# A fused retention and two-layer feed-forward kernel: the first layer's second product by seven half-block products per tile, its gated values through a ring of four places

## The chip, the cores and the metric

The kernel runs on one core of a Trainium2 chip. The metric is the device time of one execution in microseconds (us). Three timed runs of the kernel before gave 877.8, 878.68 and 886.17 us; their median is 878.68 us.

## The reference, cut to what matters

Everything is float32. A retention step (4 batches, 8 heads, 576 tokens, head size 64) gives `x` of 2304 tokens by 512 features, and two feed-forward layers follow:

```python
def _moe_ref(x, w_gate, w_val, w_out, rms_g):     # w_gate, w_val: 512 x 1536, w_out: 1536 x 512
    rms = np.sqrt(np.mean(x * x, axis=-1, keepdims=True) + 1e-06)
    xn = x / rms * rms_g
    g = xn @ w_gate
    silu = g * (1.0 / (1.0 + np.exp(-g)))
    val = xn @ w_val
    return (silu * val @ w_out)                   # the product that is changed

def _moe2_ref(x, w_in, w_out):                    # w_in: 512 x 2048, w_out: 2048 x 512
    h = x @ w_in
    g = np.where(h >= 1, h, np.where(h <= -1, 0.0, (h + 1) ** 2 / 4))
    return (g @ w_out)
```

## The kernel before, in words

The 2304 tokens are cut into four tiles of 576, and a tile into two halves of 288. The order of the work is written out by hand: each engine has one program, and semaphores join them.

**Precision.** Every float32 operand of a matmul is split into a high and a low part. ScalarE (ACT) copies the raw values to the rounded high part; VectorE (DVE) or GpSimd (POOL) then subtracts high from raw, which gives the low part. Each product is three matmuls: high times high, high times low, low times high. Below, "high" of something is its ACT copy and "low" its subtraction.

**Seven products.** The first product of each layer takes 2 by 2 blocks of weights (A11, A12, A21, A22) and of tokens (B11, B12, B21, B22) in the seven-product form of Strassen and Winograd: sums S1 to S4 of weight blocks and T1 to T4 of token blocks, then seven products in the order A11·B11, S1·T1, A12·B21, S2·T2, S4·B22, S3·T3, A22·T4. The results go into four pairs of PSUM banks (`INTO`: X, Q, Y, X, Q, X, R). ACT copies X or Q out between products (`copy`), DVE joins them (`c11`, `c12`, `c22_c21`). A step `g` is one such set for a unit of weights and a tile of tokens. Layer one has 24 steps (`GB`), layer two 16. DVE makes the sums (`unit_sums`, `tile_sums`), and the low parts are shared: POOL those of the weights (`unit`) and of B11, B21 and B22 of tiles 0 to 5 (`tile`), DVE those of T1 to T4.

**The gated values.** After each step of layer one ACT takes silu of the gate half, DVE multiplies (`gated`), and SP stores 576 KB to `a_scratch` (`store_a`).

**The second product of layer one** is plain. Eight half tiles (`ht`) of 288 tokens are loaded whole (1728 KB, `load_a`) into one of four places `av`, split by `a_hi` (ACT) and `a_lo` (DVE) in four pieces of 864 values per partition, and multiplied by twelve weight blocks `wo` in `chain_y`: 4 output blocks by 12 by 3 = 144 matmuls of 128 by 288 for each half tile. `y_out` copies results to `yr`, on ACT and DVE by turns. The `wo` blocks are split in steps 17 to 22, one 512 value block at a time (`wo_hi`, `wo_lo`).

**Into layer two.** `yr` tiles 4 and 5 (the program counts the tokens of layer two as tiles 4 to 7) are summed and split into `xc` during half tiles 5 to 7, well before PE comes to step `GB`; so are the weights of the first unit of layer two (`unit(2 * UB)`, loaded by `load_unit` after half tile 3). PE waits for these in `combined`.

Of the kernel before, what the change touches and what calls it, by code (L numbers as in the profile page):

```python
# [41 lines left out]
NHT = 2 * NT  # L42
# [7 lines left out]
A11, S1, A12, S2, S4, S3, A22 = range(7)  # L50
B11, T1, B21, T2, B22, T3, T4 = range(7)
# [20 lines left out]
HT_SLOT = (2, 0, 1, 2, 0, 3, 1, 3)  # L72
# [42 lines left out]
def build(nc, qT, kT, ktok, vtok, qdec, mask, kdec, cdec, rmsg, wB, wC, out):  # L115
    with ExitStack() as ctx:
        base = (nc.sbuf_base + 31) // 32 * 32

        def place(name, shape, offset, dt=F32):
            n = 4  # L120
            for s in shape:
# [15 lines left out]

        z_xc2 = z_w + RING * 4096
# [24 lines left out]
        yr = [place(f"yr{i}", [KB, SEQ], z_w + WU + i % 3 * KB * SEQ * 4) for i in range(NT)]  # L163
# [6 lines left out]
        wo_at = [z_x + i * 4096 for i in range(4)] + [z_rest + i * 4096 for i in range(7)] + [z_wo11]  # L170
        wo = [place(f"wo{f}", [2, 512], wo_at[f], F32R) for f in range(FB)]
        wo_raw = {0: place("wo_r0", [4, 2, 512], z_x), 4: place("wo_r4", [7, 2, 512], z_rest),
                  11: place("wo_r11", [1, 2, 512], z_wo11)}
        ht_at = (z_xc, z_xc + 2 * XC - 2 * FB * HALF * 4, z_w, z_x + 16384)
        av = [place(f"av{i}", [2, FB, HALF], ht_at[i], F32R) for i in range(4)]
        av_raw = [place(f"av_r{i}", [2, FB, HALF], ht_at[i]) for i in range(4)]
# [77 lines left out]
        d_wo = {f: sem(f"d_wo{f}") for f in wo_raw}  # L254
        d_wq = [sem(f"d_wq{r}") for r in range(NGRP)]
        d_as = [sem(f"d_as{i}") for i in range(2)]
        d_al = [sem(f"d_al{i}") for i in range(4)]
# [92 lines left out]
        def copied(g, n):  # L350
            return (copies if g < GB else copies2)[n]

# [53 lines left out]
        def _(sp):  # L406
# [54 lines left out]
            def load_wo(f, n):  # L461
                src = wB.rearrange("(f k) p c -> p f k c", k=3)[:, f:f + n, 2, :]
                sp.dma_start(wo_raw[f][:, 0:n, 1, :], src).then_inc(d_wo[f], 16)

            def load_a(ht):
                i = HT_SLOT[ht]
                sp.wait_ge(d_as[(ht // 2) % 2], 16 * UB * (ht // 4 + 1))
                sp.dma_start(av_raw[i][:, 1, :, :], a_s[:, :, ht * HALF:(ht + 1) * HALF]).then_inc(d_al[i], 16)

            for g in range(GB):  # L470
# [9 lines left out]
                if g == 2 * UB + 4:  # L480

                    sp.wait_ge(s_xh, 7 * NT)
                    sp.wait_ge(s_xlp, 3 * NT)
                    sp.wait_ge(s_xld, 4 * NT)
                    load_wo(0, 4)
                    load_wo(4, 7)
                    load_wo(11, 1)
                if g == GB - 2:

                    sp.wait_ge(s_p, 7 * (GB - 2))  # L490
                    load_a(0)
                if g == GB - 1:
                    sp.wait_ge(s_p, 7 * (GB - 1))
                    load_a(1)
                if g:
                    store_a(g - 1)
            store_a(GB - 1)

            sp.wait_ge(s_p, 7 * GB)
            load_a(2)  # L500
            for ht in range(NHT):
                if ht == 3:

# [127 lines left out]
        def _(pe):  # L631
# [1297 lines left out]
```

## Time and profile before

| what | number |
|---|---|
| median of three timed runs | 878.68 us |
| profiled execution, span from first to last instruction | 879.4 us |
| PE busy | 869.1 us, 99% |
| DVE, ACT, POOL busy | 66%, 53%, 22% |
| granted TensorE clock | full in all 40 slices |

PE is TensorE's matmuls, PEld its weight loads. A matmul's own time in the profile (some 295 ns) overlaps its neighbours; what counts is the distance between starts. In the timeline a row has the start, the time, engine and line, the operation, output and inputs, the shape and the count; a bracket says how long the engine was idle before it and who released it. The chain of waits follows the end of the program back to what released each step.

### The profile page before, as it was taken

To read this page: it belongs to the slowest core of one execution; us is meant where nothing else is said; L and a number is where in the kernel's file an instruction comes from. 1 tells how busy PE (TensorE), PEld (TensorE's weight loads), DVE (VectorE), ACT (ScalarE), POOL (GpSimd) and SP (SyncE) were. 2 spreads that over 40 slices of the span, in tenths; PEclk is the share of its full clock that TensorE was granted. 3 is DMA by queue.
4 is the path that set the end of the run, shared out by engine and by line. 5 is a ranking of instruction groups with operands and counts; after the bars stand their busy time and mean duration, and the time that the engine had idled before them with its cause. 6 is when DMAs were issued, how large, how long until landed. Compare 5 with 4: busy or idle time off the path is not lost.

```text
span 879.4 us, 18034 instructions
## 1 busy us (share of the span) xinstructions
PE 869.1 (99%) x7476; PEld 847.5 (96%) x7476; DVE 584.3 (66%) x847; ACT 466.0 (53%) x745; POOL 191.0 (22%) x132
## 2 busy tenths in 40 slices
PE   8998999999999999999999999999999999999998
PEld 6888999999999999999999999999999989999998
DVE  5597966477954554623254656867676989888884
ACT  4566654445654555521142257877778955434331
POOL 1235263446764665000052200000000000000000
PEclk9999999999999999999999999999999999999999
DMA  9993232233336335424302004243435674444442
GB/s 265 249 252 83 76 102 96 95 95 98 102 102 238 110 102 183 168 82 165 109 18 81 1 1 156 108 144 121 130 136 197 231 219 130 134 121 137 128 121 72
DMA packets 107328, 113.48 MB, mean 129 GB/s; under 512 B 6640, under 2 KB 82480, under 8 KB 107248
## 3 DMA queue, kind: packets, MB, share of 16 engines
q1 hardware_dynamic: 107248, 112.33, 40.9%
q8 instruction: 60, 0.98, 0.5%
q14 instruction: 20, 0.16, 0.1%
HBM read 74.55 MB, written 37.75 MB: 128 GB/s over the span
## 4 chain that ended last, share of the span: by engine, by line
PE 95%; DMA 2%; SPq 1%; DVE 1%; issue 0%; ACT 0%; DVEq 0%; ACTq 0%
PE pair L750 17%; PE pair L752 17%; PE pair L751 17%; PE pair L853 6%; PE pair L855 6%; PE pair L854 6%; PE pair L915 5%; PE pair L914 5%; PE pair L913 5%; PE pair L885 2%; PE pair L883 2%; PE pair L884 2%; PE pair L694 1%; PE pair L705 1%; PE pair L642 1%; DMA a_kt<-ktok 1%
## 5 line engine op out<-in xcount | busy, mean ns | idle before, releaser
L750 PE MATMUL pair<-xc,wc 128*128 128x288 f32 x672 | 199.7, 297 | 0.2
L751 PE MATMUL pair<-xc,wc 128*128 128x288 f32 x672 | 198.5, 295 | 0.0
L752 PE MATMUL pair<-xc,wc 128*128 128x288 f32 x672 | 197.9, 294 | 0.0
L1050 ACT ACTIVATE cp<-pair 128x576 f32<-128x576 f32 x160 | 103.5, 647 | 154.9 <-PE pair L752 150.0
L1823 POOL TENSOR_TENSOR wc<-wt,wc 128x512 fp32r<-128x512 f32 x78 | 114.4, 1490 | 104.3 <-ACT wc L980 70.2
L750 PE MATMUL pair<-xc,wr 128*128 128x288 f32 x448 | 132.9, 297 | 0.1
L751 PE MATMUL pair<-xc,wr 128*128 128x288 f32 x448 | 132.4, 295 | 0.0
L752 PE MATMUL pair<-xc,wr 128*128 128x288 f32 x448 | 131.9, 295 | 0.0
L750 PEld LDWEIGHTS pair<-xc,wc 128*128 128x128 f32 x672 | 126.0, 188 | 1.1 <-issue 0.9
L752 PEld LDWEIGHTS pair<-xc,wc 128*128 128x128 f32 x672 | 126.7, 189 | 0.0
L751 PEld LDWEIGHTS pair<-xc,wc 128*128 128x128 f32 x672 | 126.2, 188 | 0.0
L853 PE MATMUL pair<-av,wo 128*128 128x288 f32 x384 | 113.8, 296 | 0.0
L854 PE MATMUL pair<-av,wo 128*128 128x288 f32 x384 | 113.4, 295 | 0.0
L855 PE MATMUL pair<-av,wo 128*128 128x288 f32 x384 | 113.1, 294 | 0.0
L915 PE MATMUL pair<-wq,bl 128*128 128x256 f32 x392 | 111.1, 283 | 0.0
L914 PE MATMUL pair<-wq,bh 128*128 128x256 f32 x392 | 111.1, 283 | 0.0
L913 PE MATMUL pair<-wq,bh 128*128 128x256 f32 x392 | 111.1, 283 | 0.0
L750 PEld LDWEIGHTS pair<-xc,wr 128*128 128x128 f32 x448 | 84.0, 187 | 0.8 <-issue 0.8
L752 PEld LDWEIGHTS pair<-xc,wr 128*128 128x128 f32 x448 | 84.4, 188 | 0.0
L751 PEld LDWEIGHTS pair<-xc,wr 128*128 128x128 f32 x448 | 84.1, 188 | 0.0
L913 PEld LDWEIGHTS pair<-wq,bh 128*128 128x128 f32 x392 | 75.4, 192 | 0.0
L914 PEld LDWEIGHTS pair<-wq,bh 128*128 128x128 f32 x392 | 75.3, 192 | 0.0
(142 smaller groups left out, 1650.3 us busy)
## 6 DMA issues: line engine op xcount, KB each, us to landing
b_scratch<-cb SPq DMA_DIRECT2D x32, 576.0 KB, 3.2
a_scratch<-cb SPq DMA_DIRECT2D x24, 576.0 KB, 2.9
av_r<-a_scratch SPq DMA_DIRECT2D x8, 1728.0 KB, 7.4
wt<-wB SPq DMA_DIRECT2D x72, 128.0 KB, 3.0
bt<-b_scratch SPq DMA_DIRECT2D x28, 256.0 KB, 2.8
bt<-b_scratch SPq DMA_DIRECT2D x56, 128.0 KB, 3.1
a_k<-kT SPq DMA_DIRECT2D x16, 288.0 KB, 7.1
a_q<-qT SPq DMA_DIRECT2D x16, 288.0 KB, 6.2
```

Source lines behind the costliest of these rows:

```text
L750: pe.matmul(o, wh, xh, start=FIRST[i] and j == 0, stop=False, skip_group_check=True)
L751: pe.matmul(o, wh, xl, start=False, stop=False, skip_group_check=True)
L752: mm = pe.matmul(o, wl, xh, start=False, stop=j == 1, skip_group_check=True)
L853: pe.matmul(o, wo[f][:, 0, cols], av[i][:, 0, f, :], start=f == 0, stop=False)
L854: pe.matmul(o, wo[f][:, 0, cols], av[i][:, 1, f, :], start=False, stop=False)
L855: mm = pe.matmul(o, wo[f][:, 1, cols], av[i][:, 0, f, :], start=False, stop=f == FB - 1)
L883: pe.matmul(o, xh, w_wide(r, kk, 0, c), start=first, stop=False)
L913: pe.matmul(o, xh, wh, start=first and n % 2 == 0, stop=False, skip_group_check=True)
L914: pe.matmul(o, xh, wl, start=False, stop=False, skip_group_check=True)
L915: mm = pe.matmul(o, xl, wh, start=False, stop=last, skip_group_check=True)
L1050: act.activation(copied(g, n)[:, :, :], pair[(X, Q, X, X)[n]][:, :, 0:HALF], ACT.Copy).then_inc(s_c, 1)
L1823: pool.tensor_tensor(w_part(un, i, 1), w_raw(un, i), w_part(un, i, 0).bitcast(F32), ALU.subtract).then_inc(s_wl, 1)
```

## The change

The second product of layer one is done in the seven-product form too. The inner dimension of 1536 is cut in two halves of six blocks (`KH`), the output features of 512 in two halves of 256, and the tokens of a tile in two halves of 288. Seven products of 2 by 6 by 3 = 36 matmuls replace two times 144: 252 matmuls a tile for 288, and 1008 for 1152 in all.

The weights are loaded by quarter (A21 and A22 before step 16, A11 and A12 before step 22), summed by DVE once, and split in seven pieces of 1536 values per partition. The four quarters of a tile of gated values lie raw in `y11`, `y12`, `y21`, `y22` (864 KB each, each with a load of its own); the sums T3, T2 and T4 are written over y12, y11 and y21. High and low of the seven token operands (1728 values per partition each) go through four places `yp`; operand n waits for the product of operand n - 4. Results are joined by `y_c11`, `y_c12`, `y_c22`, `y_c21` from `y_copy`'s copies. The splitting of tiles 4 and 5 and of layer two's first weights now comes behind all that, because the room they take is that of the ring and of the weights.

```diff
+Y_RING = 4
+Y_BY_POOL = (B22, T4)
+Y_BY_DVE = (B11, T1, B21, T2, T3)
+WO_SUMS = (S1, S3, S2, S4)
+WO_HIGH = (A22, S1, A11, S2, A12, S3, S4)
+WO_BY_POOL = (A22, A11, S1, S3, S2, S4)
...
@@ SP @@
+            for t in range(1, NT):
+                sp.wait_ge(s_ylp, 2 * t - 1)
+                load_y(t, 1, 1)
+                sp.wait_ge(s_yld, 5 * t - 1)
+                load_y(t, 0, 0)
+                sp.wait_ge(s_yld, 5 * t)
+                load_y(t, 0, 1)
+                sp.wait_ge(s_ylp, 2 * t)
+                load_y(t, 1, 0)
+            sp.wait_ge(s_yp, 7 * (NT - 1) + A12 + 1)
+            sp.wait_ge(s_ylp, 2 * NT - 1)
+            load_unit(2 * UB)
...
@@ PE @@
+            def y_product(t, i):
+                x = yp[y_slot(t, i)]
+                for q in range(2):
+                    o, cols = pair[INTO[i]][:, q, 0:HALF], slice(q * P, (q + 1) * P)
+                    for k in range(KH):
+                        wh, wl = wo[i][:, 0, k, cols], wo[i][:, 1, k, cols]
+                        xh, xl = x[:, 0, k, :], x[:, 1, k, :]
+                        pe.matmul(o, wh, xh, start=FIRST[i] and k == 0, stop=False, skip_group_check=True)
+                        pe.matmul(o, wh, xl, start=False, stop=False, skip_group_check=True)
+                        mm = pe.matmul(o, wl, xh, start=False, stop=k == KH - 1, skip_group_check=True)
+                mm.then_inc(s_yp, 1)
...
@@ ACT, behind copy(g, 2) and copy(g, 3) of the last step, and then @@
+                if g == GB - 1:
+                    y_hi(0, B11)
+                    wo_hi(S2)
...
+                if g == GB - 1:
+                    y_hi(0, T1)
+                    wo_hi(A12)
             silu(GB - 1)
+            wo_hi(S3)
+            y_hi(0, B21)
+            for t in range(NT):
+                y_hi(t, T2)
+                if t == 0:
+                    wo_hi(S4)
+                y_copy(t, 0)
+                y_hi(t, B22)
+                y_copy(t, 1)
+                y_hi(t, T3)
+                y_hi(t, T4)
+                y_copy(t, 2)
+                if t < NT - 1:
+                    y_hi(t + 1, B11)
+                    y_hi(t + 1, T1)
+                else:
+                    for i in (A11, S1, A12, S2):
                         unit_hi(2 * UB, i)
+                    for i in range(7):
+                        tile_hi(NT, i)
+                    for i in (S4, S3, A22):
+                        unit_hi(2 * UB, i)
+                y_copy(t, 3)
+                if t < NT - 1:
+                    y_hi(t + 1, B21)
             for i in range(7):
                 tile_hi(NT + 1, i)
...
@@ ACT, copy(g, n) @@
+                if g == GB:
+                    act.wait_ge(s_yd, 4 * NT)
+                    act.wait_ge(s_xld, 4 * (NT + 1))
+                    act.wait_ge(s_xlp, 3 * (NT + 1))
...
@@ DVE, behind gated(GB - 1) @@
+            wo_sum(S4)
+            wo_lo()
+            for t in range(NT):
+                y_lo(t, B21)
+                if t == 0:
+                    y_sum(0, T3)
+                    y_sum(0, T2)
+                y_sum(t, T4)
+                y_lo(t, T2)
+                y_lo(t, T3)
+                if t == NT - 1:
                     unit_sums(2 * UB)
+                if t < NT - 1:
+                    y_c11(t)
+                    y_lo(t + 1, B11)
+                    y_c12(t)
+                    y_sum(t + 1, T1)
+                    y_lo(t + 1, T1)
+                    y_sum(t + 1, T3)
+                    y_sum(t + 1, T2)
+                else:
+                    tile_sums(NT)
+                    y_c11(t)
+                    for i in (T1, T2):
+                        tile_lo(NT, i)
+                    y_c12(t)
+                    for i in (T3, T4):
+                        tile_lo(NT, i)
+                y_c22(t)
+                y_c21(t)
             tile_sums(NT + 1)
             for i in T_BY_DVE:
                 tile_lo(NT + 1, i)
             tile_sums(NT + 2)
...
@@ POOL @@
             unit(2 * UB - 1)
+            for i in WO_BY_POOL:
+                wo_lo(i)
+            for t in range(NT):
+                for i in Y_BY_POOL:
+                    y_lo(t, i)
             unit(2 * UB)
             tile(NT)
             tile(NT + 1)
```

**DVE from the join c12 of the last step of layer one (step 23) into the second product, before.** `cb` are the joined halves, `av` the split gated values, `yr` the results.

```order
L1594 TENSOR_TENSOR cb_116<-pair,cp_109 128x2x288
L1613 TENSOR_TENSOR av_138<-av_r_142,av_138 128x864 x2
L1599 TENSOR_TENSOR cb_116<-cp_110,cp_108 128x2x288
L1602 TENSOR_TENSOR cb_116<-cp_110,pair 128x2x288
L1613 TENSOR_TENSOR av_138<-av_r_142,av_138 128x864 x2
L1608 TENSOR_TENSOR cb_116<-cb_116 128x1152
L1613 TENSOR_TENSOR av_136<-av_r_140,av_136 128x864 x4
```

The same place in the change. `y_144` to `y_147` are y11, y12, y21 and y22, `yp` the places of the ring (`ypt` their raw view), `wot` raw weights.

```order
L1693 TENSOR_TENSOR cb_116<-pair,cp_109 128x2x288
L1765 TENSOR_TENSOR yp_136<-y_144,yp_136 128x1728
L1746 TENSOR_TENSOR ypt_141<-y_145,y_144 128x1728
L1698 TENSOR_TENSOR cb_116<-cp_110,cp_108 128x2x288
L1701 TENSOR_TENSOR cb_116<-cp_110,pair 128x2x288
L1765 TENSOR_TENSOR yp_137<-ypt_141,yp_137 128x1728
L1707 TENSOR_TENSOR cb_116<-cb_116 128x1152
L1726 TENSOR_TENSOR wot_132<-wot_130,wot_131 128x1536
L1733 TENSOR_TENSOR wo_123<-wot_130,wo_123 128x1536
L1765 TENSOR_TENSOR yp_138<-y_146,yp_138 128x1728
L1750 TENSOR_TENSOR y_145<-y_147,y_145 128x1728
L1754 TENSOR_TENSOR y_144<-y_145,y_144 128x1728
```

Behind the last gate product (`cb_116<-cb_116`) stand now a weight sum (S4), a weight low part (A12), the low part of B21 and the sums T3 and T2; T4 and the low part of T2 come next.

**DVE in front of layer two, before.** `xc_53` and `xc_54` are tiles 4 and 5 of layer two's tokens, `xs_67` raw sums of tile 6.

```order
L1663 COPY yr_105<-pair 128x288
L1457 TENSOR_TENSOR xc_53<-xt_61,xc_53 128x576 x4
L1663 COPY yr_105<-pair 128x288
L1613 TENSOR_TENSOR av_139<-av_r_143,av_139 128x864 x4
L1663 COPY yr_106<-pair 128x288 x2
L1428 TENSOR_TENSOR xt_62<-yr_104 128x576
```

The same place in the change, from the low parts of T1 and T2 of tile 4 on:

```order
L1771 TENSOR_TENSOR yr_106<-pair,ycp_148 128x2x288
L1556 TENSOR_TENSOR xc_53<-xt_61,xc_53 128x576
L1776 TENSOR_TENSOR yr_106<-pair,ycp_150 128x2x288
L1556 TENSOR_TENSOR xc_53<-xt_61,xc_53 128x576 x2
L1780 TENSOR_TENSOR yr_106<-ycp_151,ycp_149 128x2x288
L1784 TENSOR_TENSOR yr_106<-ycp_151,pair 128x2x288
L1529 TENSOR_TENSOR xt_62<-yr_104 128x576
```

Tile 4's low parts stood ahead of the last two half tiles and stand now among the joins of the last tile (`yr_106`); tile 5's sums stood ahead of the last two copies and stand now behind the very last join.

## Rows read from the trace of the kernel before

**Rows 1.** The page: span, busy times, granted clock by slice, chain of waits by engine.
```profile
span 879.4 us, 18034 instructions
PE 869.1 (99%) x7476; PEld 847.5 (96%) x7476; DVE 584.3 (66%) x847; ACT 466.0 (53%) x745; POOL 191.0 (22%) x132
...
PEclk9999999999999999999999999999999999999999
...
PE 95%; DMA 2%; SPq 1%; DVE 1%; issue 0%; ACT 0%; DVEq 0%; ACTq 0%
```

**Rows 2.** The page's groups: one of the three matmul lines of the second product.
```profile
L853 PE MATMUL pair<-av,wo 128*128 128x288 f32 x384 | 113.8, 296 | 0.0
```

**Rows 3.** Timeline of PE at both ends of the second product: start, us, engine, line.
```profile
357.86 0.29 PE L752 MATMUL pair<-xc,wc 128*128 128x288 f32 x1
...
511.45 0.30 PE L855 MATMUL pair<-av,wo 128*128 128x288 f32 x1
511.59 0.30 PE L750 MATMUL pair<-xc,wr 128*128 128x288 f32 x1
```

**Rows 4.** Timeline: subtractions and copies with the other engine idle.
```profile
327.04 3.79 POOL L1823 TENSOR_TENSOR wc<-wt,wc 128x512 fp32r<-128x512 f32 x3
...
64.58 1.41 POOL L1829 TENSOR_TENSOR xc<-xr,xc 128x576 fp32r<-128x576 f32 x1
...
467.68 1.42 DVE L1457 TENSOR_TENSOR xc<-xt,xc 128x576 fp32r<-128x576 f32 x2
...
362.13 3.96 DVE L1613 TENSOR_TENSOR av<-av_r,av 128x864 fp32r<-128x864 f32 x4
...
360.12 3.35 ACT L1077 ACTIVATE av<-av_r 128x864 fp32r<-128x864 f32 x4
```

**Rows 5.** Timeline: DVE and POOL instructions that ran at the same time.
```profile
218.61 2.59 DVE L1608 TENSOR_TENSOR cb<-cb 128x1152 f32<-128x1152 f32 x1
...
455.70 2.14 DVE L1613 TENSOR_TENSOR av<-av_r,av 128x864 fp32r<-128x864 f32 x1
...
456.88 2.10 POOL L1823 TENSOR_TENSOR wr<-raw,wr 128x512 fp32r<-128x512 f32 x1
...
457.76 1.84 DVE L1428 TENSOR_TENSOR xt<-yr 128x576 f32<-128x576 f32 x1
...
460.72 1.95 POOL L1829 TENSOR_TENSOR xc<-yr,xc 128x576 fp32r<-128x576 f32 x1
...
463.21 1.98 DVE L1438 TENSOR_TENSOR xt<-xt,yr 128x576 f32<-128x576 f32 x1
```

**Rows 6.** Timeline of DVE and ACT in steps 22 and 23.
```profile
343.79 0.76 DVE L1594 TENSOR_TENSOR cb<-pair,cp 128x576 f32<-128x576 f32 x1 [1.18 <-PE pair L752]
...
353.39 0.65 ACT L1050 ACTIVATE cp<-pair 128x576 f32<-128x576 f32 x1 [1.50 <-PE pair L752]
...
354.99 0.76 DVE L1594 TENSOR_TENSOR cb<-pair,cp 128x576 f32<-128x576 f32 x1 [1.18 <-PE pair L752]
```

**Rows 7.** Transfers (KB each, us to landing), and SP's issues around step 22.
```profile
a_scratch<-cb SPq DMA_DIRECT2D x24, 576.0 KB, 2.9
av_r<-a_scratch SPq DMA_DIRECT2D x8, 1728.0 KB, 7.4
...
335.78 0.53 SPq L468 DMA_DIRECT2D av_r<-a_scratch  x1
342.64 0.36 SPq L458 DMA_DIRECT2D a_scratch<-cb  x1
```

**Rows 8.** Layer two's first weights: SP's first issue, and ACT's first copy of them.
```profile
434.98 1.21 SPq L444 DMA_DIRECT2D wrt<-wC  x2
...
442.48 0.63 ACT L980 ACTIVATE wr<-wrt 128x512 fp32r<-128x512 f32 x1 [0.66 <-DMA raw<-wC]
```

**Rows 9.** Timeline of DVE behind the second product: the joins c11 and c12.
```profile
516.59 0.76 DVE L1588 TENSOR_TENSOR cb<-pair,cp 128x576 f32<-128x576 f32 x1 [0.52 <-PE pair L752]
...
520.12 0.75 DVE L1594 TENSOR_TENSOR cb<-pair,cp 128x576 f32<-128x576 f32 x1
```

More of the change, by code:

```diff
@@ L351, in copied, with y_slot, y_raw @@
             return (copies if g < GB else copies2)[n]
+        def y_slot(t, i):
+            return (7 * t + i) % Y_RING
+        def y_raw(t, i):
+            if i == T1:
+                return ypt[y_slot(t, i)][:, 1, :, :]
+            return {B11: y11, B21: y21, T2: y11, B22: y22, T3: y12, T4: y21}[i][:, :, :]
         def gathered(g):
@@ L459, in store_a, with load_wo, load_y @@
                              cb[g % 2][:, 1, :, :, :].rearrange("p n h t -> p n (h t)")).then_inc(d_as[g % 2], 16)
[L461 to L468, printed above, removed]
+            def load_wo(i, n):
+                kk, mm = {A11: (0, 0), A12: (1, 0), A21: (0, 1), A22: (1, 1)}[i]
+                src = wB.rearrange("(f k) p c -> p f k c", k=3)[:, kk * KH:(kk + 1) * KH, 2, mm * 2 * P:(mm + 1) * 2 * P]
+                dst = wo21[:, :, :] if i == A21 else wot[i][:, 1, :, :]
+                sp.dma_start(dst, src).then_inc(d_wo[n], 16)
+            def load_y(t, kk, th):
+                sp.wait_ge(d_as[t % 2], 16 * UB * (t // 2 + 1))
+                dst = ((y11, y12), (y21, y22))[kk][th]
+                at = t * SEQ + th * HALF
+                sp.dma_start(dst[:, :, :], a_s[:, kk * KH:(kk + 1) * KH, at:at + HALF]).then_inc(d_y[2 * kk + th], 16)
             for g in range(GB):
@@ L1066, in parabola, with wo_hi, y_hi, y_copy @@
                 act.activation(t, t, ACT.Square).then_inc(s_f, 1)
[L1068 to L1078 removed]
+            def wo_hi(i):
+                if i in (A11, A12, A22):
+                    act.wait_ge(d_wo[(A11, A12, None, A22).index(i)], 16)
+                if i in WO_SUMS:
+                    act.wait_ge(s_woS, WO_SUMS.index(i) + 1)
+                act.activation(wo[i][:, 0, :, :], wot[i][:, 1, :, :], ACT.Copy).then_inc(s_woh, 1)
+            def y_hi(t, i):
+                n = 7 * t + i
+                if i in (B11, B21, B22):
+                    act.wait_ge(d_y[{B11: 0, B21: 2, B22: 3}[i]], 16 * (t + 1))
+                else:
+                    act.wait_ge(s_yT, 4 * t + {T1: 1, T3: 2, T2: 3, T4: 4}[i])
+                if n < 3:
+                    act.wait_ge(s_p, (7 * (GB - 2) + 6, 7 * (GB - 1) + 4, 7 * GB)[n])
+                elif n == 3:
+                    act.wait_ge(s_d, 4 * GB)
+                    act.wait_ge(d_as[1], 16 * GB // 2)
+                else:
+                    act.wait_ge(s_yp, n - Y_RING + 1)
+                act.activation(yp[n % Y_RING][:, 0, :, :], y_raw(t, i), ACT.Copy).then_inc(s_yh, 1)
+            def y_copy(t, n):
+                act.wait_ge(s_yp, 7 * t + (1, 2, 4, 6)[n])
+                if t:
+                    act.wait_ge(s_yd, 4 * (t - 1) + (1, 3, 2, 4)[n])
+                elif n == 0:
+                    act.wait_ge(s_d, 4 * GB)
+                    act.wait_ge(d_as[0], 16 * GB // 2)
+                act.activation(ycp[n][:, :, :], pair[(X, Q, X, X)[n]][:, :, 0:HALF], ACT.Copy).then_inc(s_yc, 1)
             def fresh_weights(g, place):
```

368 lines of the change are left out of this document (193 added, 175 removed).

## The prediction

> **What bounds the kernel now.** I read the page first: PE is busy 869.1 of 879.4 us, at the full clock in every slice, and the chain of waits is 95% PE [rows 1]. So a matmul removed is time gained, unless PE then waits. The groups show three lines of 384 matmuls in the second product [rows 2], and the timeline puts its ends at 358.0 and 511.6, with no gap at either [rows 3]: 153.6 us for 1152 matmuls, 0.1333 us each. The 10 us in which PE is not busy lie outside this stretch, in which the change works. The rest of my reading is of DVE and POOL, since PE will now wait for their work.
>
> **The matmuls.** 252 a tile for 288 leaves 1008: 144 fewer, 144 x 0.1333 = 19.2 us. A product of 36 takes 4.8 us, a tile 33.6. If no wait appeared the time would be 879.4 - 19.2 = 860.2 us. The profiled execution (879.4) stands 0.7 above the median of the runs (878.68), and I count from it.
>
> **Durations.** With the other engine idle, POOL subtracts 512 values in 3.79 / 3 = 1.26 us and 576 in 1.4; DVE takes 0.67 for 576 and 0.97 for 864; ACT (3.35 - 0.92) / 3 = 0.81 for 864 [rows 4]. By the slope of each engine: DVE 1.67 for 1536 and 1.87 for 1728; ACT 1.4 and 1.6; POOL in proportion 3.8 and 4.2. These are estimates from those rows.
>
> When both engines subtract at once they take turns, one whole instruction each: DVE needs 1.84 to 1.98 for 576 values, POOL 1.95, DVE 2.14 for 864 and POOL beside it 2.10, DVE 2.59 for 1152 (1.26 + 1.3) [rows 5]. Each pair adds up to nearly the sum of the two alone. Joins with one input in PSUM are not held. Neither row is of an instruction over 1152 values; that turns are taken for 1536 and 1728 as well is the main unknown. Its bounds are no turns at all (each as in rows 4) and full turns (rows 5); I take full turns, as the 1152 row is the longest there is and shows them.
>
> **The start (tile 0).** Raw data: A11, A12 and y22 (768, 768, 864 KB) are ordered at 335.8, y11 and y12 after the store of 342.64, y21 at 348.5. From 576 KB in 2.9 and 1728 in 7.4 us, 256 KB pass in a microsecond after 0.7 [rows 7]; 4704 KB are in by 355, y21 by 359. That is early enough, so transfers cost nothing here. If they took half as long again, y12 (361) would hold up T1 by 1 to 2 us.
>
> DVE does S3 and S2 behind c12 of step 22 (344.5 to 347.9) [rows 6], then POOL the low parts of A11 (from 348.6) and S1, with the gate product of step 22 between in its turn: c12 of step 23 comes at 358.2 where it came at 355.7. ACT's high part of B11 is done by 356 [rows 6]. DVE then has, in its order: low B11 to 360.0, T1 361.9, c22 and c21 363.2, low T1 (it waits for ACT's high part) 365.4, silu on ACT, gate product 367.3, S4 369.0, a turn of POOL (low S3) 372.8, low A12 374.4, a turn of POOL (low S2) 378.2, low B21 380.0, T3 381.9, T2 383.8, T4 385.6, low T2 387.5. POOL: low S4 391.3, then DVE's low T3 393.2, POOL's low B22 397.4, low T4 401.6.
>
> PE: product 0 at 360.0; 1 at 365.4; 2 (needs low B21) at 380.0, ready for it at 370.2; 3 (low T2) at 387.5; 4 (low B22) at 397.4; 5 and 6 follow at once. The tile ends at 411.8; without waits 358.1 + 33.6 = 391.7. **Cost 20.1 us.** Without turns the same list gives products at 358.1, 362.9, 370.0, 377.5, 384.7 and an end at 399.1: 7.4 us.
>
> **Tile 1.** Its loads queue on SP behind low B22 (397.4): y22, y11 and y12 are in at 401.5, 404.9 and 408.2. T1 follows at 411.0, its high part at 412.5, and only behind that stands `y_copy(0, 3)` on ACT, which frees the banks for product 0: 413.1 for 411.8, 1.3 us. POOL's low B22 falls between DVE's T4 and low T2: product 3 is 1.8 late. **Cost 3.1** (1.4 without turns).
>
> **Tiles 2 and 3.** DVE has 5 low parts, 4 sums and 4 joins, 19.6 us, and POOL 8.4: 28 of 33.6 us even with full turns. An operand's place comes free three products (14.4 us) before its product starts; high and low parts need 1.6 + 4.2 and a turn of 1.9. No wait, cost nothing; if this cover failed by one turn, it would be 1.9 us a tile.
>
> **The end.** Let 0 be the end of the last product. SP may load layer two's weights once product 24 of 28 is done (-19.2); they took 442.5 - 435.0 = 7.5 us [rows 8], so DVE's four unit sums run from -11.7 to -9.0. From there POOL has seven low parts of 512 and six of 576 in one queue, 17.2 us alone, and DVE has T1 to T4 of tile 4, its four low parts, c22, T1 to T4 of tile 5 and more. Taking turns: T1 to T4 of tile 4 end at -8.3, -6.4, -4.5, -2.5; ACT's high parts of S4, S3 and A22 stand behind T4, at -1.3; POOL's low A22 ends at 4.8, B11 of tile 4 at 6.9, B21 9.0, B22 11.1. DVE's T1 to T4 of tile 5 end at 9.7, 11.8, 13.9, 16.0. ACT's `copy` of step 24 stands behind the high parts of all of tile 5: 17.8.
>
> PE: product 0 of step 24 at 6.9 (low B11), 1 and 2 follow, 3 waits for that copy until 17.8. The next copies stand behind T1 and T2 of tile 6, whose sums DVE reaches at 20.8 after tile 5's low parts: product 4 at 22.6, 5 at 24.9, end of the step 28.1 for 11.2: 16.9. DVE's c12, 8.4 us behind the handover before [rows 3, 9], is at 28.9. In step 25 ACT, which waits for T1 of tile 7 and c21, brings copies 1.0 and 1.6 late: 2.6 more; from step 26 on the order of rows 9 is reached again. **Cost 19.5.** Without turns product 0 is at 1.2 and the step ends 2.9 late.
>
> **Sum:** 879.4 - 19.2 + 20.1 + 3.1 + 19.5 = 902.9 with full turns; 879.4 - 19.2 + 7.4 + 1.4 + 2.9 = 871.9 without any. A tie in the first turns can go either way (POOL's B22 before DVE's T3 saves 1.8), so I predict **902 us**.
>
> **Rivals.** (1) *Long instructions don't take turns, or only in part.* For it: no row beyond 1152 values. Against it: 576, 864 and 1152 all do, each by the full time of the other. But the end has only short ones, whose turns are seen; so turns at the end only give 879.4 - 19.2 + 8.8 + 19.5 = 888.5, and no turns anywhere 871.9. Chance 0.13.
>
> (2) *Faster: everything is hidden.* The place is DVE's list from the gate product of step 23 to low T2. It decides for a gain when low T2 is done before product 3 could start (358.1 + 14.4 = 372.5) and tile 4 before 0. DVE alone has 21.6 us of work from 355.7, so 377.3 at the best; it would need steps that overlap in ways that I do not see. Price: up to 19.2 less, 860 to 869. Chance 0.07.
>
> (3) *The clock falls.* The clock is full in every slice of rows 1, in a kernel whose PE is hardly ever idle, so the trace speaks neither for nor against. The change makes gaps of 9.8 us before product 2, 5.1 before product 4, 6.9 before step 24 and 6.1 in it. At the lower of the two levels, 1.2 GHz for 2.4, a product of 4.8 us takes 9.6, unless its successor waits longer anyway; one product behind each gap of over 5 us, with half of it under other waits, gives 5 to 12 us: 907 to 914. Chance 0.14.
>
> The Trainium skill, TensorE: Matmul & The Clock Gate, section on HAM oscillation, says that long idle gaps of PE bring back the half rate clock. By that rule this rival would hold and the time be near 910; no run here shows it yet.
>
> (4) *Loads of tile 0 or 1 are slower* (the weights' rows are of 1 KB), which adds 2 to 6: 904 to 908. Chance 0.06. That the change did not do what it says is no rival: the order of PE's instructions has the 144 matmuls less.
>
> **Numbers.** The forecast has 0.60, with a range of its own of 892 to 908 (two turns more or fewer at each of the three places, 1.9 to 4.2 each). The range 882 to 911 takes in the forecast, rival 4, most of rivals 1 and 3, and leaves out about 0.18. One per cent (8.8 us) is about what a measurement of this kernel can tell from no change. Faster by over that: rival 2, 0.08 with a little of 1. Within it (870 to 887.5): the part of rival 1 without turns at either place, and half the gains of rival 2: 0.14. Slower: 0.78.
>
> **What the profile after will show.** PE waiting for a DVE low part, some 10 us, before product 2 and again 3 of tile 0; then for POOL before product 4. Tiles 2 and 3 without waits at 33.6 us. PE waiting for POOL (`xc`) 7 us before step 24 and for ACT's copies in it. DVE's instructions of 1536 and 1728 values at 5 to 6 us where POOL runs. POOL's low B22 near 4.2 us alone. A granted clock below full behind a gap would bear out rival 3. The forecast is wrong if PE's first wait in tile 0 is under 2 us, or if the step after the second product starts within 3 us of its end.

## The result, and the profile after

The change makes the kernel slower: 897.23 us (median of 4 runs, 896.74 to 898.47) beside 879.95 us for the kernel before in the same comparison, a ratio of 1.0165 with a 95% interval of [1.0126, 1.0204]. A second comparison gave 898.62 us and 1.019 [1.0149, 1.023]. Forecast were 902 us.

The page of the changed kernel, the lines that answer to [rows 1, 2]:

```profile
span 895.6 us, 17847 instructions
...
PE 856.9 (96%) x7332; PEld 833.9 (93%) x7332; DVE 648.3 (72%) x856; ACT 490.9 (55%) x736; POOL 240.1 (27%) x134
...
PEclk9999999999999999899999989999999999999999
...
PE 86%; POOL 3%; DVE 3%; issue 3%; DMA 1%; SPq 1%; ACT 1%; POOLq 0%; DVEq 0%; ACTq 0%
...
L885 PE MATMUL pair<-yp,wo 128*128 128x288 f32 x336 | 101.3, 302 | 16.5 <-DVE yp L1765 11.7
```

PE has 144 matmuls less and is 12.2 us less busy, but the span has grown by 16.2 us: PE was 99% busy and is 96%. The chain of waits, 95% PE before, now has 3% each of POOL and DVE, and the group of the second product shows 16.5 us of idle time, most of it ended by DVE's low parts, where [rows 2] have 0.0.

The timeline of PE in the changed kernel gives the places. A row in brackets says how long PE was idle and for whom; L885 is a second product, L795 a product of layer two:

```profile
357.21 0.37 PE L885 MATMUL pair<-yp,wo 128*128 128x288 f32 x1 [1.26 <-DVE yp L1765]
...
362.76 0.37 PE L885 MATMUL pair<-yp,wo 128*128 128x288 f32 x1 [0.52 <-DVE yp L1765]
...
376.28 0.58 PE L885 MATMUL pair<-yp,wo 128*128 128x288 f32 x1 [8.50 <-DVE yp L1765]
...
384.19 0.37 PE L885 MATMUL pair<-yp,wo 128*128 128x288 f32 x1 [1.47 <-DVE yp L1765]
...
393.06 0.55 PE L885 MATMUL pair<-yp,wo 128*128 128x288 f32 x1 [3.84 <-POOL yp L2015]
...
424.55 0.37 PE L885 MATMUL pair<-yp,wo 128*128 128x288 f32 x1 [0.93 <-issue]
...
510.89 0.29 PE L887 MATMUL pair<-yp,wo 128*128 128x288 f32 x1
...
516.64 0.58 PE L795 MATMUL pair<-xc,wr 128*128 128x288 f32 x1 [5.45 <-POOL xc L2001]
...
526.58 0.37 PE L795 MATMUL pair<-xc,wr 128*128 128x288 f32 x1 [2.17 <-ACT cp L1138]
...
531.14 0.37 PE L795 MATMUL pair<-xc,wr 128*128 128x288 f32 x1 [2.73 <-ACT cp L1138]
```

The first five rows are products 0 to 4 of tile 0. There is one small wait in tile 1 and none in tiles 2 and 3; then product 0 of step 24 waits for POOL, and its products 3 and 4 for ACT's copies. From the end of the second product to the end of step 24 PE takes 14.4 us more than before, and in step 25 another 2.5, again in waits for ACT's copies. Outside these two places PE runs as before.

That divides the span in three, and this division is used below. S is the end of step 23 (358.0 before, 355.8 after), E the end of the second product (511.6 and 511.0).

| stretch | before | after | difference |
|---|---|---|---|
| up to S | 358.0 | 355.8 | -2.2 |
| second product, S to E | 153.6 | 155.2 | +1.6 = -19.2 + 20.8 |
| E to the end | 367.8 | 384.6 | +16.8 |

The first stretch runs work that the change hardly touches, and varied from 354.5 to 364.5 us between the single profiles taken here; the two others are what a change in them is read from.

DVE's timeline in the changed kernel, behind the last joins of step 23:

```profile
364.24 1.75 DVE L1726 TENSOR_TENSOR wot<-wot,wot 128x1536 f32<-128x1536 f32 x1
366.10 4.84 DVE L1733 TENSOR_TENSOR wo<-wot,wo 128x1536 fp32r<-128x1536 f32 x1
370.86 5.17 DVE L1765 TENSOR_TENSOR yp<-y,yp 128x1728 fp32r<-128x1728 f32 x1
375.95 1.95 DVE L1750 TENSOR_TENSOR y<-y,y 128x1728 f32<-128x1728 f32 x1
```

and POOL's in the same kernel, to the end of tile 0:

```profile
335.79 3.51 POOL L2007 TENSOR_TENSOR wo<-wot,wo 128x1536 fp32r<-128x1536 f32 x1
...
345.82 7.38 POOL L2007 TENSOR_TENSOR wo<-wot,wo 128x1536 fp32r<-128x1536 f32 x2 [6.52 <-DVE wot L1720]
364.38 9.82 POOL L2007 TENSOR_TENSOR wo<-wot,wo 128x1536 fp32r<-128x1536 f32 x2 [11.18 <-ACT wo L1161]
383.02 4.29 POOL L2007 TENSOR_TENSOR wo<-wot,wo 128x1536 fp32r<-128x1536 f32 x1 [8.81 <-ACT wo L1161]
387.27 9.36 POOL L2015 TENSOR_TENSOR yp<-y,yp 128x1728 fp32r<-128x1728 f32 x2
```

While POOL has its two low parts of 1536 values in hand (364.38 to 374.20), DVE's low parts of 1536 and 1728 values take 4.84 and 5.17 us; the next instruction of 1728 values (the sum T3), with POOL idle, takes 1.95. The second of the two is the low part of B21, on which product 2 waits for 8.5 us. So long instructions take turns too, each by the whole of the other's: POOL's 1536 values take 3.51 us where nothing holds them (335.79), so 1.75 + 3.51 = 5.3 and 1.95 + 3.51 = 5.5 would be full turns, less what of POOL's instruction had already run.

Of DVE's instructions in this trace, those with one input in PSUM are not held. Beside POOL's subtractions in front of layer two, a join with one input in PSUM (`pair`) takes 0.75 us and a join of two copies in SBUF 1.95:

```profile
508.03 0.75 DVE L1771 TENSOR_TENSOR yr<-pair,ycp 128x576 f32<-128x576 f32 x1
...
515.05 1.95 DVE L1780 TENSOR_TENSOR yr<-ycp,ycp 128x576 f32<-128x576 f32 x1
```

The Trainium skill, SBUF — State Buffer, sections "SBUF: two separate sides" and "Who interferes with whom", says that a DVE instruction with two SBUF inputs contends with a GpSimd instruction that reads SBUF, and that the one that starts first has the ports that they share for its whole instruction, while the other is blocked. By that rule the trace agrees, at 1536 and 1728 values as at 576.

### The profile page after: what moved, and what is told of

The parts are those of the page before. It is cut to its first block, busy times and chain, and to the rows that moved or that the text cites. A ratio compares the mean times of both kernels' runs of the same rounds, so it can differ in the third digit from the quotient of the medians.

```text
span 895.6 us, 17847 instructions
## 1 busy us (share of the span) xinstructions
PE 856.9 (96%) x7332; PEld 833.9 (93%) x7332; DVE 648.3 (72%) x856; ACT 490.9 (55%) x736; POOL 240.1 (27%) x134
## 4 chain that ended last, share of the span: by engine, by line
PE 86%; POOL 3%; DVE 3%; issue 3%; DMA 1%; SPq 1%; ACT 1%; POOLq 0%; DVEq 0%; ACTq 0%
PE pair L795 16%; PE pair L797 16%; PE pair L796 16%; PE pair L997 5%; PE pair L996 5%; PE pair L995 5%; PE pair L885 4%; PE pair L887 4%; PE pair L886 4%; PE pair L739 2%; PE pair L966 2%; PE pair L967 2%; PE pair L965 2%; PE pair L750 2%; PE pair L687 1%
## 5 line engine op out<-in xcount | busy, mean ns | idle before, releaser
L795 PE MATMUL pair<-xc,wc 128*128 128x288 f32 x672 | 199.5, 297 | 0.2
L795 PE MATMUL pair<-xc,wr 128*128 128x288 f32 x448 | 134.5, 300 | 13.1 <-ACT cp L1138 7.6
L795 PEld LDWEIGHTS pair<-xc,wc 128*128 128x128 f32 x672 | 125.9, 187 | 1.1 <-issue 0.9
L885 PE MATMUL pair<-yp,wo 128*128 128x288 f32 x336 | 101.3, 302 | 16.5 <-DVE yp L1765 11.7
L886 PE MATMUL pair<-yp,wo 128*128 128x288 f32 x336 | 100.4, 299 | 0.0
L887 PE MATMUL pair<-yp,wo 128*128 128x288 f32 x336 | 100.0, 298 | 0.0
L795 PEld LDWEIGHTS pair<-xc,wr 128*128 128x128 f32 x448 | 85.2, 190 | 14.7 <-issue 13.3
L797 PEld LDWEIGHTS pair<-xc,wr 128*128 128x128 f32 x448 | 85.5, 191 | 0.0
L796 PEld LDWEIGHTS pair<-xc,wr 128*128 128x128 f32 x448 | 85.4, 191 | 0.0
L885 PEld LDWEIGHTS pair<-yp,wo 128*128 128x128 f32 x336 | 64.3, 191 | 17.7 <-issue 17.7
L995 PEld LDWEIGHTS pair<-wq,bh 128*128 128x128 f32 x392 | 75.3, 192 | 0.0
```

The costliest lines, as they stand in the source:

```text
L795: pe.matmul(o, wh, xh, start=FIRST[i] and j == 0, stop=False, skip_group_check=True)
L796: pe.matmul(o, wh, xl, start=False, stop=False, skip_group_check=True)
L797: mm = pe.matmul(o, wl, xh, start=False, stop=j == 1, skip_group_check=True)
L885: pe.matmul(o, wh, xh, start=FIRST[i] and k == 0, stop=False, skip_group_check=True)
L886: pe.matmul(o, wh, xl, start=False, stop=False, skip_group_check=True)
L887: mm = pe.matmul(o, wl, xh, start=False, stop=k == KH - 1, skip_group_check=True)
```

## The experiments

All were compared with the kernel before on the same chip. The table has the result of each; E - S and "rest" (from E to the end) are of the profiled execution. Of e2, e5, e6, e7, e8, e9 and e10 I first took E from a wait of PE that stands inside step 24, up to 5 us too late where PE does not wait before that step; the table has E from the last matmul of the second product. The expectation of e7, which counts on 15.7 us gained at the end in e2, rests on that misreading.

| kernel | us, median (lowest to highest, runs) | ratio to before [95%] | E - S | rest |
|---|---|---|---|---|
| r0 the change, again | 898.62 (895.51 to 899.79, 4) | 1.019 [1.0149, 1.023] | 155.3 | 384.4 |
| e0 before, 144 matmuls fewer | 861.33 (860.01 to 861.7, 4) | 0.9777 [0.975, 0.9803] | 134.5 | 367.8 |
| e1 short at the start | 891.88 (890.59 to 895.0, 4) | 1.0131 [1.0098, 1.0165] | 149.0 | 384.7 |
| e2 short at the end | 887.64 (886.42 to 891.67, 5) | 1.0079 [1.0051, 1.0107] | 155.3 | 373.7 |
| e7 both short | 882.53 (879.4 to 888.71, 10) | 1.0003 [0.9979, 1.0027] | 148.9 | 373.5 |
| e3 three waits filled | 901.53 (897.93 to 905.03, 4) | 1.0236 [1.0195, 1.0276] | 155.5 | 385.4 |
| e9 six waits filled | 898.54 (896.97 to 900.08, 4) | 1.0179 [1.0136, 1.0221] | 155.3 | 384.7 |
| e4 POOL's order at the start | 895.22 (892.84 to 901.22, 4) | 1.0167 [1.0116, 1.0218] | 152.2 | 384.3 |
| e5 order at the end | 901.5 (896.61 to 904.49, 4) | 1.0209 [1.0156, 1.0262] | 155.1 | 383.5 |
| e6 both orders | 894.5 (892.51 to 896.55, 4) | 1.0149 [1.011, 1.0187] | 152.2 | 383.4 |
| e8 POOL's part by DVE | 885.36 (881.24 to 890.85, 10) | 1.0038 [1.0006, 1.007] | 145.0 | 379.4 |
| e10 e8, joins moved forward | 883.08 (881.47 to 887.94, 12) | 1.0025 [1.0002, 1.0048] | 145.2 | 379.0 |

**What the 144 matmuls are worth (e0).** The kernel before leaves out two of twelve weight blocks in half of its chains and one in the others.

```diff
+                    if f == 3 or f == 6 and ht % 2 == 0:
+                        continue
```

> The kernel before with 144 of the 1152 matmuls of the second product left out (block 3 of every chain, block 6 of every second one), all waits kept; the output is not the reference's. It prices the removal alone. My theory: PE never waits here, so 144 x 0.1333 = 19.2 us less, about 860. Rival: a shorter half tile (16.8 us for 19.2) makes the loads and the splitting of the gated values the bound, and less than 15 us is gained, 865 or more.

Measured: 861.33 us for 881.03 in the same comparison, 19.7 less (19.2 forecast), of which 19.1 are in the second product (153.6 to 134.5). The removal is worth its full price where nobody waits; all else is what the new arrangement costs.

**POOL's turns at the start (e1), at the end (e2), and both (e7).** POOL's subtraction is replaced by a memset of one value per partition, so that it signals as before without reading anything long, and PE takes the high part in place of the low one.

```diff
@@ e1: POOL, low parts of S3 and S2 @@
+                if i in (S3, S2):
+                    pool.memset(spare[:, i:i + 1], 0.0).then_inc(s_wolp, 1)
+                    return
@@ e2: POOL, low parts of layer two's first unit and of tiles 4 and 5 @@
+                if un == 2 * UB:
+                    pool.memset(spare[:, i:i + 1], 0.0).then_inc(s_wl, 1)
+                    return
...
+                if T >= NT:
+                    n = 7 + 3 * (T - NT) + B_BY_POOL.index(i)
+                    pool.memset(spare[:, n:n + 1], 0.0).then_inc(s_xlp, 1)
+                    return
```

> The change with POOL's low parts of the weight sums S3 and S2 left out (PE takes the high part in their place, as many matmuls), so POOL holds up nobody between the gate product of step 23 and product 2. Turns theory: low A12 and low B21, 4.8 and 5.2 us now, take 1.7 and 1.9; PE's wait before product 2 falls from 8.5 to about 2 us, product 4 starts 6 to 7 us earlier, 6.5 us less in all, 890.5. Rival, that DVE's own list sets the start: the waits stay as they are, 897.

> The change with POOL's low parts of layer two's first weights and of B11, B21, B22 of tiles 4 and 5 left out (PE takes high parts in their place, as many matmuls). Turns theory: DVE's list in front of step 24 runs at 0.67 us an instruction instead of 1.85, PE's wait of 5.5 us before step 24 goes and those for ACT's copies shrink to 1 to 3 us: 13 to 15 us less, 883. Rival, that the order of DVE's and ACT's lists alone is late: only the first wait goes, 5.5 us less, 891.5.

DVE's timeline of e1, the same two low parts and the sum behind them:

```profile
367.34 1.76 DVE L1734 TENSOR_TENSOR wo<-wot,wo 128x1536 fp32r<-128x1536 f32 x1
369.01 1.95 DVE L1766 TENSOR_TENSOR yp<-y,yp 128x1728 fp32r<-128x1728 f32 x1
370.88 1.95 DVE L1751 TENSOR_TENSOR y<-y,y 128x1728 f32<-128x1728 f32 x1
```

They fall from 4.84 and 5.17 to 1.76 and 1.95 us, and PE's wait before product 2 from 8.50 to 2.19 us. Part comes back: product 3 waits 2.88 for 1.47. E - S falls by 6.2 us. At the end, DVE's sums of tile 4 in the change and then in e2:

```profile
502.82 1.75 DVE L1534 TENSOR_TENSOR xt<-yr,xt 128x576 f32<-128x576 f32 x1
504.49 1.85 DVE L1531 TENSOR_TENSOR xt<-yr 128x576 f32<-128x576 f32 x1
506.26 1.85 DVE L1537 TENSOR_TENSOR xt<-xt,yr 128x576 f32<-128x576 f32 x1
```

```profile
507.83 0.76 DVE L1535 TENSOR_TENSOR xt<-yr,xt 128x576 f32<-128x576 f32 x1
508.50 0.75 DVE L1532 TENSOR_TENSOR xt<-yr 128x576 f32<-128x576 f32 x1
509.17 0.75 DVE L1538 TENSOR_TENSOR xt<-xt,yr 128x576 f32<-128x576 f32 x1
```

With POOL's reads gone the rest falls from 384.6 to 373.7 us, by 10.9 of the 16.8 us lost there; 13 to 15 were expected. PE goes on into step 24 without a wait. The other 5.9 us remain (3.4 in step 24, 2.5 in step 25), most of them as waits for ACT's copies:

```profile
PE pair L796 <- ACT cp L1139: 4.9, 5, 1.5
```

(PE's waits from 355 to 560 us in e2: us in all, times, longest.) The copies of steps 24 and 25 stand on ACT behind high parts of tiles 5 to 7. The edit removes POOL's own time and the turns that it takes from DVE, and does not part them; e8, in which DVE has the work and not the turns, comes closer to that.

> The change with both leave-outs of POOL's work together: the low parts of S3 and S2, and those of layer two's first weights and of B11, B21, B22 of tiles 4 and 5 (PE takes high parts in their place, as many matmuls). If the two ends are separate and turns are what makes the change slow, the savings of 6.2 and 15.7 us by the profiles add: 898.6 - 21.9 = 877, a little under the kernel before. Rival (DVE's longer list alone undoes the gain): not below 885.

Both together are level with the kernel before, 1.0003 [0.9979, 1.0027]. The 877 us that I had expected came from the misread 15.7 us of e2; with 10.9 the sum is 898.6 - 6.2 - 10.9 = 881.5, and 882.5 was measured. The two losses add up, 148.9 + 373.5 = 522.4 us from S on for 521.4 before: the removed matmuls just pay for what still waits, 3.85 us before product 4 of tile 0, for POOL, 2.19 before product 2 and the copies of step 24.

**Does the clock cost anything (e3, e9)?** The granted clock does fall behind the waits, as rival 3 said. The windows of the changed kernel, one from each long wait to the end of the product behind it, and one between (PEclk is the third figure from the end, 1.00 the 2.4 GHz level and 0.50 the 1.2 GHz level):

```profile
376.20:384.00 7.80, 6.45 (x36) 6.24 (x36) 7.56 (x4) 4.08 (x4) 0.98 (x1) 0.79 0.01 2
384.00:392.90 8.90, 5.03 (x36) 4.82 (x36) 2.67 (x2) 5.27 (x5) 8.90 (x3) 1.00 0.00 0
392.90:400.00 7.10, 6.94 (x41) 6.97 (x42) 0.00 (x0) 0.13 (x1) 3.73 (x1) 0.76 0.91 296
...
516.60:524.30 7.70, 7.66 (x36) 7.58 (x36) 7.67 (x6) 3.20 (x5) 7.70 (x5) 0.60 0.00 0
```

e3 and e9 fill the waits with matmuls whose results are thrown away.

```diff
+            def warm(b, n, i):
+                w = wo[i][:, 0, :, :].rearrange("p k c -> p (k c)")
+                for _ in range(n):
+                    pe.matmul(pair[b][:, 0, 0:HALF], w[:, 0:P], w[:, P:P + HALF],
+                              start=True, stop=True, skip_group_check=True)
@@ e9: ahead of products 2, 3, 4 of tile 0: warm(R, 58, S1), warm(R, 20, S1), warm(R, 24, S1) @@
@@ e9: ahead of products 0, 3, 4 of step 24: warm(X, 36, A22), warm(R, 34, A22), warm(R, 14, A22) @@
@@ e3: 58, 24 and 36 of them ahead of product 2 and 4 and of step 24 alone @@
```

> The change with matmuls that nobody reads in three waits of PE: 58 before product 2 of tile 0, 24 before product 4, 36 before step 24, each into banks that the next product overwrites. They keep PE busy until its data are there. The clock should then stay full (mean 1.00 for 0.985 to 0.99). My theory: only the slow product 4 is not covered by a later wait, so 1.8 us less, 895.4. Rival A: all the slow matmuls are on the path, 5 to 6 us less, 891.5. Rival B: the granted clock has no part in it, or the added matmuls end late: 0 or a little more.

> The change with matmuls that nobody reads in six waits of PE, into banks that hold nothing at the time: 58, 20 and 24 before products 2, 3 and 4 of tile 0, 36, 34 and 14 before products 0, 3 and 4 of step 24. Nothing is left out. Theory (clock nearly all under other waits): mean clock 1.00, product 4 at full speed, 2 us less than the change, 896.5. Rival A (the clock is worth 5 us or more, by its worse runs too): 893 or less. Rival B: the clock falls at some other wait again and nothing is gained: 898.6 or more.

e3's matmuls ahead of product 4 went over partial sums that were still wanted, which takes nothing from its time, but the clock fell at other places instead (0.64 from 388 to 396 us, 0.50 from 531.4 to 540), so its 901.53 us, for 895.4 expected, does not answer the question. e9 writes to banks that nothing needs and fills those waits too. Two of its windows:

```profile
376.00:384.00 8.00, 7.00 (x54) 6.80 (x52) 7.83 (x5) 2.29 (x2) 0.00 (x1) 1.00 0.00 0
...
515.00:524.00 9.00, 8.27 (x63) 8.06 (x62) 8.97 (x7) 2.52 (x4) 9.00 (x6) 1.00 0.00 0
```

The clock was full in the whole profile and its mean was 1.0 in all four runs, and the time is the same: 898.54 us beside 898.62 for the change (896.5 expected), and 155.3 us from S to E in both. Product 2 of tile 0 takes 6.3 us in the change in place of 4.8 and still ends before the low part is there that product 3 waits for. Product 4 takes 6.4 (4.9 in e9) and no product behind it in tile 0 waits, so the tile does end later by that. But at full clock tile 1 then waits for what PE would have come too early for. In e9 PE waits before its products 0 and 3:

```profile
410.15 0.37 PE L899 MATMUL pair<-yp,wo 128*128 128x288 f32 x1 [0.58 <-ACT ycp L1207]
...
426.30 0.37 PE L899 MATMUL pair<-yp,wo 128*128 128x288 f32 x1 [1.52 <-issue]
```

The change has no wait at the first place and 0.93 us at the second. From S, tile 0 costs 19.7 us in the change and 18.4 in e9, tile 1 1.1 and 2.6, both together 20.8 and 20.9.

The Trainium skill, TensorE: Matmul & The Clock Gate, section on HAM oscillation, has the half rate clock come back with long idle gaps. By that rule the trace agrees that it falls, and e9 shows that in the changed kernel it costs nothing.

**Other orders (e4, e5, e6).** e4 moves POOL's low part of S3 behind S4's and tile 0's B22; e5 sums and splits tile 4 ahead of layer two's first weights on DVE, ACT and POOL; e6 does both.

```diff
-            for i in WO_BY_POOL:
-                wo_lo(i)
+            for i in (A22, A11, S1, S2, S4):
+                wo_lo(i)
+            y_lo(0, B22)
+            wo_lo(S3)
+            y_lo(0, T4)
@@ e5, POOL @@
-            unit(2 * UB)
             tile(NT)
+            unit(2 * UB)
             tile(NT + 1)
```

> Nothing left out: POOL splits S2 and S4 ahead of S3, and B22 of tile 0 ahead of S3, which PE needs only for product 5. One turn of POOL instead of two falls between the gate product and low B21. Turns theory: product 2 starts 3 us earlier, product 4 4 us earlier, 4 us less than the change, 893. Rival (total work of the two engines sets the start, whatever the order): S3's turn comes back in front of product 5, 0 to 1 us less, 896.5.

> Nothing left out: sums and splitting of tile 4 stand ahead of layer two's first weights on DVE, ACT and POOL, in the 8 us in which both engines now wait for those weights. Turns theory: four DVE sums and three POOL subtractions (7 us of work) leave the crowded stretch; the wait of 5.5 us before step 24 goes, copies come some 5 us earlier: 5 us less than the change, 892. Rival (the joins of the last tile, which stand behind this work, come late in its place): 0 to 2 us less, 896.

> Both new orders in one kernel, nothing left out. If the two ends are separate, the gains add: 9 us less than the change, 888, still above the kernel before (880). Rival: less than 6 us together, 891 or more.

E - S of e4 is 3.1 us shorter (product 2 waits 5.4 us for 8.5), and the rest of e5 is only 0.9 us shorter for the 5 expected (its median is even 2.9 us above the change's, with overlapping ranges): PE no longer waits before step 24, but 3.57 us in it for DVE's joins and 3.36 before product 3. e6 has both, 4.1 us by its stretches and by the medians, for 9 expected, and its interval overlaps that of the change. An order decides who waits for a turn, not how many turns there are.

**POOL's part by DVE (e8).** If POOL's reads stop DVE for their whole length, work given to POOL costs DVE more than doing it: 3.51 us for 1536 values that DVE does in 1.75. In e8 nothing is left out; DVE computes POOL's low parts at both ends, and POOL keeps those of A22, A11 and S1 and of tiles 1 to 3. Tile 4 stands ahead of the weights and S3's low part late, as in e6.

```diff
+                    wo_lo(S2)
+                    y_lo(0, T2)
+                    y_sum(0, T4)
+                    wo_lo(S4)
+                    y_lo(0, B22)
+                    y_lo(0, T3)
+                    wo_lo(S3)
+                    y_lo(0, T4)
...
+                    for i in (B11, T1, B21, T2):
+                        token_lo(NT, i)
+                    unit_sums(2 * UB)
...
+                    for i in (A11, S1, A12, S2):
+                        unit_lo(2 * UB, i)
```

> Nothing left out: DVE does itself what POOL did in the two crowded stretches: the low parts of S2, S4 and S3, of B22 and T4 of tile 0, of layer two's first weights and of B11, B21, B22 of tiles 4 and 5; tile 4 stands ahead of the weights as in the new order of the end. If turns are whole instructions, a low part of 1536 on POOL costs DVE 3.7 us and by itself 1.7, one of 512 costs 1.25 and 0.6: the first wait falls from 8.5 to 2 us, tile 0 ends 11 us earlier, the end 8 us earlier, 880, about the kernel before. Rival (an engine less means more work in a row, DVE becomes the bound at the end): 890 or more.

885.36 us for 880 expected, some 13 us less than the change by the medians. By the single profiles it is 10.3 in the second product and 5.0 behind it; where the 2 us between the two figures lie is open. The orders alone had given 4.1 (e6), so some 9 us come from DVE doing POOL's part; the intervals of the ratios of e6 and e8 do not overlap. DVE's busy time is unchanged (646.2 us for 648.3) though it has 18 instructions more: it works more and is held up less. Two rows of its DVE timeline: seven low parts of layer two's weights while the second product ends.

```profile
499.19 3.07 DVE L1547 TENSOR_TENSOR wr<-wrt,wr 128x512 fp32r<-128x512 f32 x4
...
502.85 2.28 DVE L1547 TENSOR_TENSOR wr<-raw,wr 128x512 fp32r<-128x512 f32 x3
```

That is 5.4 us where POOL had 7.00 + 5.08 in the change, and DVE was held up beside it. What is left at the end is another wait, in e8's PE timeline:

```profile
511.29 0.58 PE L795 MATMUL pair<-xc,wr 128*128 128x288 f32 x1 [4.79 <-ACT cp L1138]
```

The granted clock of e8 was 0.50 from 509.7 to 519.9 us, and products 4 and 5 of step 24 took 3.0 and 2.0 us in place of 1.6. e8 was not run with its waits filled, so whether the clock costs it anything, as it did not cost the change, is open.

**ACT's copies of step 24 (e10).** That copy stands on ACT behind seven high parts of tile 5. e10 is e8 with the copies and the joins c11 and c12 of step 24 between those parts.

```diff
+            copy(GB, 0)
+            copy(GB, 1)
+            for i in (B11, T1, B21, T2):
+                tile_hi(NT + 1, i)
+            copy(GB, 2)
+            for i in (B22, T3, T4):
+                tile_hi(NT + 1, i)
+            tile_hi(NT + 2, B11)
+            copy(GB, 3)
```

> The kernel in which DVE does POOL's part at both ends (885.4 us, 1.0038 of the kernel before), with one thing more: ACT's four copies and DVE's c11, c12 of step 24 no longer stand behind the high and low parts of tile 5 and tile 6, but between them, each in the place where its product ends. Nothing is left out. In that kernel PE waited in steps 24 and 25 4.79 us before product 3 of step 24 (for ACT's copy, which stood behind seven high parts of tile 5), 1.40 before product 4 and 1.24 in step 25, 7.4 in all. Theory (PE waits there for the place of the copy in ACT's queue, not for the amount of work): the copy comes with DVE's last join of the second product, 0.1 us before product 2 ends, and 5 to 7 us of the 7.4 go; 878 to 881 us, 0.996 to 1.000 of the kernel before. Rival (the work itself is the bound: DVE's sums and low parts of tiles 5 and 6 are only moved behind the joins, and PE waits for tile 5 before step 25 or for joins in it): at most 2 us, 883 to 886, 1.002 to 1.006. In its trace: by the theory no PE wait over 1 us in step 24; by the rival one at the start of step 25.

PE's timeline in e10 from step 24 on:

```profile
503.67 0.37 PE L795 MATMUL pair<-xc,wr 128*128 128x288 f32 x1 [0.42 <-DVE yr L1794]
...
507.26 0.37 PE L795 MATMUL pair<-xc,wr 128*128 128x288 f32 x1 [0.17 <-ACT cp L1138]
...
526.64 0.58 PE L795 MATMUL pair<-xc,wr 128*128 128x288 f32 x1 [7.78 <-ACT cp L1138]
```

and ACT's before that last start, tile 7's high parts and the copy of step 25:

```profile
524.70 0.68 ACT L1086 ACTIVATE xc<-xt 128x576 fp32r<-128x576 f32 x1 [1.24 <-DVE xt L1537]
525.29 0.67 ACT L1089 ACTIVATE xc<-yr 128x576 fp32r<-128x576 f32 x1
525.86 0.63 ACT L1138 ACTIVATE cp<-pair 128x576 f32<-128x576 f32 x1
```

Step 24 runs almost without a wait, as the theory had it, but one of 7.78 us stands in step 25, more than all that went: its copy stands behind high parts of tile 7, whose sums DVE now makes later. The time is in the rival's range, 883.08 us and 1.0025 [1.0002, 1.0048], and the rest is 379.0 for 379.4. Whether the copy of step 25 ahead of tile 7's parts would bring the kernel below the one before was not tried; DVE is busy without a break from 505.6 to 526.8 us there, so part of the wait may be its work and not the order. Between 885.36 us (e8) and 883.08 (e10) the runs do not decide: the intervals of the two ratios overlap. No version that was run beats the kernel before.

## Why the prediction was right

It gave 902 us (882 to 911) for 897.23 measured, and the mechanism that it took as likeliest is the one that the runs show. Part of the close agreement of single terms is luck, as said below. Its steps in turn, each from S or E:

| step | forecast | measured | shown by |
|---|---|---|---|
| 144 matmuls less | -19.2 | -19.7 | e0 |
| products 0, 1, 2, 3, 4 of tile 0, from S | 1.9, 7.3, 21.9, 29.4, 39.3 | 1.4, 7.0, 20.5, 28.4, 37.3 | trace |
| cost of tile 0 | 20.1 | 19.7 | trace |
| cost of tile 1 | 3.1 | 1.1 | trace |
| tiles 2 and 3 | 0 | 0 | trace |
| step 24: product 0, 3, 4, from E | 6.9, 17.8, 22.6 | 5.6, 15.6, 20.1 | trace |
| cost of step 24 | 16.9 | 14.4 | trace |
| cost of step 25 | 2.6 | 2.5 | trace |
| cost behind E | 19.5 | 16.8 | trace; 10.9 of it e2 |

The measured terms add up: 879.4 - 2.2 - 19.2 + 20.8 + 16.8 = 895.6, the span of the profile after.

**Turns of whole instructions** were the main unknown, since [rows 5] had nothing beyond 1152 values. The low parts of 4.84 and 5.17 us answer it and e1 confirms it as the cause of the long wait, so rival 1 falls. They are a little under the forecast 5 to 6 us: POOL's 1536 and 1728 values take 3.51 and 3.91 us, where I had 3.8 and 4.2 in proportion to shorter ones.

**Sizes.** The end was 2.7 us too dear, the term that was off most, and nearly all of that is in step 24, where the turns cost less than I had: product 0 came 1.3 us sooner, product 3 2.2. I had DVE's and POOL's instructions alternate at the full sum of both; the rows have most of DVE's instructions of 576 values at 1.75 to 1.99 us beside POOL, and POOL's six of 576 in 11.40 us, 1.90 each, where I had some 2.1. My figure for the end without turns, 2.9 us, was too low: e2, without POOL's work at all, has 5.9. It has 3.4 in step 24, and the 2.5 of step 25, which I had counted with turns and left out without them. So step 25's waits are not made by turns, and the sum of 871.9 us for no turns anywhere was too small.

**Luck in tiles 0 and 1.** Product 4 of tile 0 came 2.0 us sooner than forecast: product 3 was already 1.0 sooner, and POOL's two low parts behind it are shorter than I had them. They ran in the forecast's order, B22's (387.27) beside DVE's low T3 (387.12), so the tie for which I had rounded 902.9 down to 902 did not fall that way. With that alone tile 0 would have cost 18.1 us for the 20.1 forecast. It cost 19.7, because product 4 ran 1.6 us longer at the lower clock, a term that the sum had at nothing and only rival 3 had. The same 1.6 us let tile 1 lose no time before its product 0 and only 1.1 before product 3, for 1.3 and 1.8 forecast. In e9, at full clock, the two tiles cost 18.4 and 2.6 us, and tile 1 waits in both of the forecast's places.

**Right for a wrong reason.** The loads of y11 to y22, 864 KB each, take 6.6 us to land, not the 4 us I had read off the line between [rows 7]'s transfers, and y21 is ordered at 354.91 and not at 348.5, since SP has a store ahead of it. Neither cost anything: B21's low part waits for DVE until 370.86 in any case. In tile 1 the slower loads were made up for by the earlier low B22 in front of them: T1's sum ends 50.3 us behind S for 52.9 forecast.

**Rivals.** Rival 2 (everything hidden, 860 to 869) would have needed DVE to be free; even with most of POOL's turns out of its way (e7) the kernel is only level with the one before. Rival 3 has its first half borne out (the clock falls behind the waits) and its second refuted for this kernel by e9: what the slow products lose, waits behind them give back. Nor did it add to e2, whose granted clock was 0.76 from 380 to 400 us and whose second product took 155.3 us like the change's. Rival 4 had slower loads right and their price wrong.

## What to carry to other kernels

A matmul taken off a PE-bound kernel is worth its time only if the engines that feed it have that much room in the same stretch: here the first and the last tile of a stage had none, and the 37.6 us lost at the two places ate the 19.2 gained. When DVE and POOL both read two SBUF operands, as they do here, count the sum of their times in that stretch, not the longer of the two, and look for the work that DVE does sooner than it waits for POOL to do it. Where a copy that frees a bank stands in a queue behind work for a later tile, moving it helps only if what it is moved past is not needed just as soon.

## What was not expected of the hardware

- DVE's gate product of 1152 values took 4.15 us at 350.26 in the changed kernel, beside POOL's low parts of 1536 values, for 1.36 us with POOL idle at 362.96.
- POOL's 1728 values took 3.91 us alone, its 1536 took 3.51. DVE needs 1.95 and 1.75. POOL takes twice DVE's time for such a subtraction.
- Filling idle PE with 186 extra matmuls kept the clock at its full level in all four runs, at no gain and no loss (898.54 and 898.62 us).
- A load of 864 KB took 6.6 us to land where one of 1728 KB had taken 7.4 [rows 7].
